# Three full token tiles and one stacked rest tile in the first token product

### Which function is being tuned?

```python
def _moe2_ref(x, w_tok1, w_tok2, w_ch1, w_ch2):   # x (4, 448, 768); w_tok1 (448, 256); w_tok2 (256, 448)
    xt = x.transpose(0, 2, 1)
    h = np.maximum(xt @ w_tok1, 0.0) @ w_tok2
    u = x + h.transpose(0, 2, 1)
    h2 = np.maximum(u @ w_ch1, 0.0) @ w_ch2       # w_ch1 (768, 1536); w_ch2 (1536, 768)
    return (u + h2).astype(np.float32)
```

### Which lines change?

The 448 tokens are laid out as three tiles of 128 and a rest of 64. The rest is loaded twice, to partitions 0 to 63 and 64 to 127 of the fourth tile, and so are the last 64 rows of `w_tok1`. ScalarE rounds all four tiles; VectorE then overwrites the lower half of the rest tile with the low part, so that high and low lie stacked in one tile. The rest takes two matmuls (high weights, low weights) and each full tile three. `KEYS` (112) is gone, `TAIL` is 64.

```diff
@@ sp (DMA issue)
-            sp.dma_start(tok1_raw[0:KEYS, :, :], w_tok1.rearrange("(t p) n -> p t n", p=KEYS)
+            whole = (KEY_TILES - 1) * P
+            sp.dma_start(tok1_raw[:, 0:KEY_TILES - 1, :], w_tok1[0:whole, :].rearrange("(t p) n -> p t n", p=P)
                          ).then_inc(tok_loaded, 16)
+            for rows in (slice(0, TAIL), slice(TAIL, P)):
+                sp.dma_start(tok1_raw[rows, KEY_TILES - 1, :], w_tok1[whole:SEQ, :]).then_inc(tok_loaded, 16)
...
-                sp.dma_start(rows_raw[0:KEYS, :, half * HALF:(half + 1) * HALF],
-                             block_scratch[j].rearrange("(t p) f -> p t f", p=KEYS)
+                columns = slice(half * HALF, (half + 1) * HALF)
+                sp.dma_start(rows_raw[:, 0:KEY_TILES - 1, columns],
+                             block_scratch[j, 0:whole, :].rearrange("(t p) f -> p t f", p=P)
                              ).then_inc(block_rows_loaded[half], 16)
+                for rows in (slice(0, TAIL), slice(TAIL, P)):
+                    sp.dma_start(rows_raw[rows, KEY_TILES - 1, columns], block_scratch[j, whole:SEQ, :]
+                                 ).then_inc(block_rows_loaded[half], 16)
@@ rows_to_hi (ScalarE)
-                act.wait_ge(block_rows_loaded[half], 16 * (b + 1))
+                act.wait_ge(block_rows_loaded[half], 48 * (b + 1))
                 columns = slice(half * HALF, (half + 1) * HALF)
-                act.activation(rows_hi[0:KEYS, :, columns], rows_raw[0:KEYS, :, columns], ACT.Copy
+                act.activation(rows_hi[:, :, columns], rows_raw[:, :, columns], ACT.Copy
@@ rows_to_lo (VectorE)
-                dve.tensor_tensor(rows_lo[0:KEYS, :, columns], rows_raw[0:KEYS, :, columns],
-                                  rows_hi[0:KEYS, :, columns].bitcast(F32), ALU.subtract
+                rest = rows_hi[TAIL:P, KEY_TILES - 1, columns]
+                dve.tensor_tensor(rest, rows_raw[TAIL:P, KEY_TILES - 1, columns], rest.bitcast(F32), ALU.subtract)
+                dve.tensor_tensor(rows_lo[:, 0:KEY_TILES - 1, columns], rows_raw[:, 0:KEY_TILES - 1, columns],
+                                  rows_hi[:, 0:KEY_TILES - 1, columns].bitcast(F32), ALU.subtract
                                   ).then_inc(rows_lo_made, 1)
@@ tokens_up (TensorE)
-                    for t in range(KEY_TILES):
-                        mm = products(psum[:, 4 + m, 0:HALF],
-                                      (tok1_hi[0:KEYS, t, units], tok1_lo[0:KEYS, t, units]),
-                                      (in_feature_order(rows_hi[0:KEYS, t, columns]),
-                                       in_feature_order(rows_lo[0:KEYS, t, columns])),
-                                      t == 0, t == KEY_TILES - 1)
+                    bank = psum[:, 4 + m, 0:HALF]
+                    rest = in_feature_order(rows_hi[:, KEY_TILES - 1, columns])
+                    pe.matmul(bank, tok1_hi[:, KEY_TILES - 1, units], rest, start=True, stop=False)
+                    pe.matmul(bank, tok1_lo[:, KEY_TILES - 1, units], rest, start=False, stop=False)
+                    for t in range(KEY_TILES - 1):
+                        mm = products(bank, (tok1_hi[:, t, units], tok1_lo[:, t, units]),
+                                      (in_feature_order(rows_hi[:, t, columns]),
+                                       in_feature_order(rows_lo[:, t, columns])),
+                                      False, t == KEY_TILES - 2)
                     mm.then_inc(tok1_ready, 1)
```

More of the change, by code:

```diff
@@ L32 @@
 C_TILES = CHANNEL_HIDDEN // P
-KEY_TILES, KEYS = 4, 112
+KEY_TILES = 4
 HALF = MODEL // 2
@@ L848, in _ @@
                 scale_heads(pair)
-            pool.wait_ge(tok_loaded, 32)
-            split(tok1_hi[0:KEYS, :, :], tok1_lo[0:KEYS, :, :], tok1_raw[0:KEYS, :, :],
+            pool.wait_ge(tok_loaded, 64)
+            split(tok1_hi[:, :, :], tok1_lo[:, :, :], tok1_raw[:, :, :],
                   10, tok_split, 1)
```

### What did one profiled run look like?

The page is one execution under the profiler, slowest core; times in us unless marked ns, Lnnn a source line. Parts: engine busy times, 40 slices in busy tenths (PEclk is TensorE's granted clock), DMA queues, the critical chain, the costliest instruction groups (busy, mean ns, idle before and its releaser), DMA issues.

```text
span 823.4 us, 13002 instructions
## 1 busy us (share of the span) xinstructions
PE 816.6 (99%) x4922; PEld 706.0 (86%) x4922; DVE 616.1 (75%) x963; ACT 427.2 (52%) x622; POOL 152.0 (18%) x132
## 2 busy tenths in 40 slices
PE   8999999999999999999999999999999999999998
PEld 6555555589999999999999999999999999999997
DVE  5899999989977675875547579777512767879885
ACT  6999999947565554812213134444311624457551
POOL 0345656332000000033332000000463000000000
PEclk9999999999999999999999999999999999999999
DMA  7556765344321221326674643533687545443433
GB/s 179 165 135 165 196 165 135 91 109 118 99 68 49 59 68 39 116 84 179 215 208 118 168 121 106 188 110 109 202 264 231 202 146 181 144 145 106 144 118 132
DMA packets 105677, 114.69 MB, mean 139 GB/s; under 512 B 38384, under 2 KB 103312, under 8 KB 105616
## 3 DMA queue, kind: packets, MB, share of 16 engines
q1 hardware_dynamic: 105392, 113.64, 48.0%
q10 hardware_dynamic: 224, 0.23, 0.1%
HBM read 84.88 MB, written 28.96 MB: 138 GB/s over the span
## 4 chain that ended last, share of the span: by engine, by line
PE 95%; DVE 2%; ACT 1%; issue 1%; DMA 1%; DVEq 0%; ACTq 0%
PE psum L1675 26%; PE psum L1677 26%; PE psum L1676 26%; PE psum L1731 8%; PE psum L1687 5%; PE psum L1758 2%; PE psum L1689 1%; ACT ring L903 1%; ACT ring L906 1%; DMA kq_raw<-kq_t 1%; DVE tile_sums L1158 0%; DVE seven_lo L1420 0%; DVE part_lo L1353 0%; DVE kq_hi L1203 0%; DVE kq_hi L1143 0%
## 5 line engine op out<-in xcount | busy, mean ns | idle before, releaser
L1353 DVE TENSOR_TENSOR part_lo<-part_raw,part_hi 128x384 fp32r<-128x384 f32 x150 | 85.1, 569 | 48.0 <-ACT part_hi L1000 47.9
L1000 ACT ACTIVATE part_hi<-part_raw 128x384 fp32r<-128x384 f32 x150 | 74.3, 516 | 82.7 <-DMA part_raw<-moe_w_ch 55.2
L1675 PE MATMUL psum<-block_hi,part_hi 128*128 128x448 f32 x252 | 91.5, 363 | 0.0
L1677 PE MATMUL psum<-block_hi,part_lo 128*128 128x448 f32 x252 | 91.3, 362 | 0.0
L1676 PE MATMUL psum<-block_lo,part_hi 128*128 128x448 f32 x252 | 90.7, 360 | 0.0
L1731 PE MATMUL psum<-ring,values 128*32 128x448 f32 x768 | 81.4, 542 | 0.3 <-issue 0.3
L903 ACT ACTIVATE ring<-psum,score_scale 128x1344 f32<-128x1344 f32 (+1 forms) x48 | 75.3, 1568 | 8.7 <-PE psum L1689 5.8
L906 ACT ACTIVATE ring<-ring,cap_col 128x1344 f32<-128x1344 f32 (+1 forms) x48 | 77.2, 1608 | 1.6
L1731 PEld LDWEIGHTS psum<-ring,values 128*32 128x32 f32 x768 | 22.9, 109 | 42.8 <-issue 42.8
L1675 PE MATMUL psum<-theta_hi,x_hi 128*128 128x384 f32 x168 | 56.4, 336 | 0.0
L1677 PE MATMUL psum<-theta_hi,x_lo 128*128 128x384 f32 x168 | 56.2, 334 | 0.0
(11 more groups left out here) (185 smaller groups left out, 2232.2 us busy)
## 6 DMA issues: line engine op xcount, KB each, us to landing
part_raw<-moe_w_ch SPq DMA_DIRECT2D x78, 192.0 KB, 2.4
kq_raw<-kq_t SPq DMA_DIRECT2D x47, 224.0 KB, 3.8
part_raw<-quad_scratch SPq DMA_DIRECT2D x48, 192.0 KB, 2.3
values<-v SPq DMA_DIRECT2D x48, 112.0 KB, 3.4
inverse_rows<-inverse_scratch SPq DMA_DIRECT2D x12, 448.0 KB, 6.2
rows_scratch<-turned SPq DMA_DIRECT2D x112, 48.0 KB, 1.7
x_rows<-rows_scratch SPq DMA_DIRECT2D x28, 192.0 KB, 2.4
block_scratch<-block_turned SPq DMA_DIRECT2D x32, 168.0 KB, 3.5
```

The lines of the kernel that those rows point to most:

```text
L1000: act.activation(part_hi[SLOTS[q]][:, :], part_raw[SLOTS[q]][:, :], ACT.Copy).then_inc(part_hi_made, 1)
L1353: dve.tensor_tensor(part_lo[slot][:, :], part_raw[slot][:, :], part_hi[slot][:, :].bitcast(F32), ALU.subtract).then_inc(part_lo_made, 1)
L1675: pe.matmul(out, left[0], right[0], start=start, stop=False)
L1677: return pe.matmul(out, left[1], right[0], start=False, stop=stop)
```

### How long did it take before?

| what | value |
|---|---|
| median of 3 runs | 824.64 us |
| the profiled execution, its time | 825.26 us |
| the profiled execution, its span | 823.4 us |
| TensorE matmul busy | 816.6 us (99%), 4922 matmuls |
| TensorE weight load busy | 706.0 us (86%) |
| VectorE busy | 616.1 us (75%) |
| ScalarE busy | 427.2 us (52%) |
| GpSimd busy | 152.0 us (18%) |
| granted TensorE clock over the span | 1.0 |
| matmuls of the first token product | 192, from 389.8 to 509.7 us |
| `part_lo`, a VectorE subtraction of 128x384 | 569 ns mean |
| load of one half's rows, issue to landing | 4.3 to 5.9 us |

### Faster or slower?

The edit hardly moved the run time (-0.15%).

| | before | changed |
|---|---|---|
| time, median (20 runs each) | 824.89 us | 823.85 us |
| ratio changed / before, with 95% interval | | 0.9985 (0.9978 to 0.9992) |
| profiled execution: time, span | 825.26, 823.4 us | 822.83, 821.0 us |
| matmuls | 4922 | 4906 |

The kernel is faster by 1.0 us by the medians and 1.2 us by the ratio (0.15%; the interval leaves out 1), where 2.0 us were forecast. The two profiled executions lie 2.4 us apart, more than the medians do: single executions of one kernel scatter by 2 us, so one pair of spans is not the effect.

The account below looks back on a forecast made before the run. TensorE was taken to bound the kernel, its matmuls busy 816.6 of 823.4 us. From 824.6 us, 2.8 us of matmuls come off and 0.35 and 0.45 us go back: 822.6 us, range 821.8 to 823.4.

Parts of the forecast that it names:

- What 11 matmuls are worth: Each of 16 accumulations drops from 12 to 11 matmuls of 0.173 us, 112 or 128 rows alike: 2.8 us removed.
- Where the waits lie: TensorE already waits for VectorE in halves 3 and 6; there 0.35 us and 0.45 us of the gain go back.
- both parts of the forecast: Half 6, wait for the first x_t sum: 0.35 us back from shorter products plus 0.1 us from splitting rows_lo.
- The other halves have a few tenths of slack each: Outside halves 3 and 6, VectorE has a few tenths of a us of slack, so nothing was counted as lost.
- A split costs about 0.1 us: Making rows_lo by two VectorE instructions costs about 0.1 us, by lengths of 384 and 1536 element subtractions; counted in half 6.
- Their issue: Three loads instead of one add some 0.6 us of issue; rows are otherwise ready microseconds before TensorE wants them.
- the wait in half 3: TensorE's weight load waits for VectorE's run ending in hidden_lo; a product 0.35 us shorter only lengthens it: 0.35 us back.
- The strongest way to no gain: Extra loads and second VectorE instruction delay rows or block operands; TensorE waits 0.3 to 0.5 us in six halves: 825 us.

### Why the gain came out at half of the forecast

The kernel went from 824.89 to 823.85 us (ratio 0.9985, 0.9978 to 0.9992). The forecast was 822.6 us, 2.0 us below the 824.6 us of three runs, with a range of 821.8 to 823.4 us, and the time lies above it. 0.25 us of the distance is the base: twenty runs of the kernel before have a median of 824.89 us and not 824.64 us. The rest is the gain: 1.0 us by the medians and 1.2 us by the ratio came, of 2.0 us.

**The main cause.** TensorE lost 16 matmuls of 0.173 us, 2.8 us, and met VectorE's work earlier and so more often unfinished. Its waits and slow restarts in this stage grew from 0.44 to 1.51 us in the trace, so 1.1 us of the 2.8 us went back. With VectorE relieved of some subtractions in both kernels, the change shortened the traced stage by 2.60 us instead of 1.78 us. So the matmuls did come off, and VectorE kept the rest. In time the relieved pair lies 1.7 to 2.2 us apart instead of 1.0 to 1.4 us; that points the same way, within the scatter.

**What 11 matmuls are worth: right.** 112 or 128 rows made no difference to the 0.17 us between starts. With 11 matmuls and nothing else of the change the kernel gained 2.0 us (ratio 0.9977, 0.9968 to 0.9985): its trace, too, shows waits for VectorE, 1.9 us where before had 0.44 us.

**Where the waits lie: right, but not all of them.** Half 3 gave back 0.25 us in the trace (0.35 forecast), half 6 0.45 us (0.45 forecast). In half 6 both parts of the forecast hold: with the loads, 11 matmuls and one subtraction it gave back 0.34 us (0.35 forecast), and the second subtraction adds 0.11 us (0.1 forecast).

**"The other halves have a few tenths of slack each": wrong.** This is the step that failed in the trace; it was stated without a row. The sum counted nothing for these halves, and half 5 gave back 0.27 us and half 7 0.11 us. In half 5, product and x_t sum follow a run of VectorE work that had the same 0.35 us less time, and the slower pair of subtractions ahead of it. Both traces of the change have these waits. With the same loads and one subtraction, and with two subtractions over the same partitions, the 11 matmuls left 0.01 and 0.02 us there: it took the change's own pair of subtractions. The 0.11 us of half 7 came with one subtraction too. All halves together gave back 1.1 us where the sum had 0.8 us.

**"A split costs about 0.1 us": too small, and counted in half 6 alone.** Splitting the subtraction over the same partitions adds 0.07 us to VectorE's run (1.66 to 1.73 us until the next start in half 6). The change's rest instruction, on partitions 64 to 127, starts only when the one ahead has ended, and so does the one behind it: 0.57 us from `hidden_lo` to it, where 0.47 us was the rule, and 1.85 us until the next start in place of 1.66 us. That is 0.3 us of VectorE's time in this run. The Trainium skill, VectorE: DVE Perf Modes, section "Two Vector instructions with no wait between them", has a model for this: an instruction whose operands start in another quadrant of 32 partitions than the last ones in the same memory is held until every earlier one has finished. The trace agrees: 498.26 follows an end at 498.24, and 498.83 an end at 498.82.

In time, the second instruction cost more than this forecast. Alone it moved the median by 0.64 us (ratio 1.0005, 0.9996 to 1.0013), 0.4 us by the ratio. On top of 11 matmuls it left 1.2 us of the 2.0 us. The changed kernel without it gained 1.7 us, with it 1.0 and 1.4 us, in two measurements. Each pair alone is within its scatter; all three point the same way, and together they give about 0.6 us (an estimate from the times of all runs, 0.3 to 1.0 us). The added loads are unlikely to be the larger part: they were in the kernel that gained 1.7 us, and 11 matmuls with two subtractions and no added loads gained no more than the change with them (ratios 0.9988 and 0.9985). Their issue grew by 1.2 us for each half, from 0.3 to 1.5 us, where the forecast said 0.6 us, and no wait came of it.

**GpSimd in half 3.** The forecast took the wait in half 3 as one for VectorE alone. Most of VectorE's run there is `u_lo`, and GpSimd's quad sums ran beside it in every trace that has these subtractions: the six took 5.44 us before the change and 5.33 us after, where some 3.3 us would do without company (an estimate from 0.61 us for one and 0.54 us between starts). With 11 matmuls alone they took 6.17 us, and half 3 lost 1.2 us instead of 0.4 us. How the sums fall against VectorE's run thus seems to set part of what the change gives back.

**What stays open.** One trace of the changed kernel has the stage 1.8 us shorter, the other 1.3 us, and the time fell by 1.0 to 1.4 us. Both traces are of executions that were 0.8 and 1.0 us faster than the kernel's median, so the median execution may well have waits that they don't show. Waits that come in some executions only would fit: of the five other kernels that keep all subtractions of `u_lo`, three show one of 0.4 to 0.65 us in their trace, before the channel tile of half 1 or half 3, where VectorE's `u_lo` ran beside GpSimd's quad sums (2.29 and 2.55 us for two subtractions in half 1, against 1.15 us). No trace of the changed kernel itself has one in half 1, so that this is the remainder was not shown. A kernel with GpSimd's sums out of the way was not tried.

**The strongest way to no gain** that was named, with waits of 0.3 to 0.5 us in six halves from late rows, did not come about: in no trace does TensorE wait for rows.

### What carries over to other kernels?

Where one engine is at 99% and another runs beside it in a fixed order, work taken off the first is gained only up to the other's slack, and that slack must be read at every point where they meet, after taking the new lead off and not only where a wait is already seen. A small instruction added on the second engine is priced by the distance to the next start, on its own partitions, and not by its elements. When the engine that is waited for is late, look whether a third engine slowed it. When an effect is under 0.3% of the time and one execution scatters by as much, measure the stage between two landmarks in the trace as well as the whole, and in more than one trace: two of the same kernel gave 1.8 and 1.3 us here.

### What did the runs show of the hardware?

Two-input VectorE subtractions and GpSimd's tensor operations slow each other. A 128x448 subtraction took 0.61 us alone and two in a row 1.15 us; beside GpSimd two took 2.29 and 2.55 us, and GpSimd's sums of 1.02 us grew to 1.28 us. In the trace of before one of GpSimd's sums, which began 0.07 us after a VectorE subtraction of 1.75 us, took 3.62 us, while that subtraction and two behind it kept their usual length. The Trainium skill, SBUF — State Buffer, section "Who interferes with whom", says that the port pair the two engines share is an exclusive lock, which a VectorE operation with two SBUF inputs takes against a GpSimd operation that reads SBUF. The traces agree in that both are prolonged, and in that they take turns: the pair of 2.29 us ended at 417.29, 0.48 us after the GpSimd sum that ended at 416.81.

A wait also costs a slow restart: after nearly every wait the second matmul starts 0.28 to 0.31 us behind the first in place of 0.20 us, so these waits, of 0.02 to 0.68 us, cost about 0.1 us more than themselves.
